# Packed-attention kernel: the products with v ahead of the next batch's first scores, two buffers for the packed values, the scale's parts moved

### Which function is being tuned?

```python
def sm_attn(qq, kk, vv):                       # scores, softmax over keys, product with values
    s = scale * np.matmul(qq, kk.transpose(0, 1, 3, 2))
    s = s - np.max(s, axis=-1, keepdims=True)
    a = np.exp(s)
    a = a / (np.sum(a, axis=-1, keepdims=True) + 1e-09)
    return np.matmul(a, vv)
p_packed = sm_attn(p, k, v)                    # 32 packed rows attend to 576 keys
out = sm_attn(q, p_packed, p_packed)           # 576 queries attend to the 32 packed rows
# batch 8, heads 8, seq 576, head_dim 64; x = out as (4608, 512)
rms = np.sqrt(np.mean(x * x, axis=-1, keepdims=True) + 1e-06)
xn = x / rms * rms_g
g = xn @ w_gate                                # 512 x 1536
val = xn @ w_val
x = (g * sigmoid(g) * val) @ w_out
h = x @ w_in                                   # 512 x 2048
return (h * sigmoid(1.702 * h)) @ w_out2
```

### What does the change do?

In each step PE does `p1(b + 1)` first, then `s1(b + 2)`, then `tp(b + 1)`, and only then the last `turn`. DVE does `front_pk` before `front_max`, ACT `front_pkT` before `front_exp`. `pk` and `pkg` have two buffers with a semaphore each. The total of squares and its mean move to the end part of step 5, the reciprocal to the end part of step 6, refine and scale from GpSimd to VectorE at the start of step 7, and both splits to step 7. The copy of the first folded chunk's low part moves to the end of step 6.

```diff
...
         self.ss_up, self.mean_done, self.root_done = sem("ss_up"), sem("mean_done"), sem("root_done")
         self.chain, self.scaled, self.a_hi, self.a_lo = sem("chain"), sem("scaled"), sem("a_hi"), sem("a_lo")
         self.a_stored = [sem("a_stored0"), sem("a_stored1")]
-        self.pk_stored, self.pkg_stored = sem("pk_stored"), sem("pkg_stored")
+        self.pk_stored = [sem("pk_stored0"), sem("pk_stored1")]
+        self.pkg_stored = [sem("pkg_stored0"), sem("pkg_stored1")]
         self.y_stored = sem("y_stored")
 
 
...
     (q0, k0, v0, a1, a1T, lT, p_sb, pk, pkT, pkg) = s.map.row(
         s.map.THIRD, ("q0", [P, G, S], F32), ("k0", [P, G, S], F32), ("v0", [P, NC, G * P], F32),
         ("a1", [P, NE, S], F32), ("a1T", [P, NC, NE * P], F32), ("lT", [P, NE, S], F32),
-        ("p_sb", [P, 2, G, NP], F32), ("pk", [P, NE, D], F32), ("pkT", [P, G, NP], F32), ("pkg", [P, G, NP], F32))
+        ("p_sb", [P, 2, G, NP], F32), ("pk", [P, 2, NE, D], F32), ("pkT", [P, G, NP], F32),
+        ("pkg", [P, 2, G, NP], F32))
 
     k1, = s.map.row(s.map.SECOND, ("k1", [P, G, S], F32))
     v1, = s.map.row(s.map.SECOND + 16 * KB, ("v1", [P, NC, G * P], F32))
...
 
         def store_pk(b):
             sp.wait_ge(pk_done, b + 1)
-            sp.dma_start(pkd[b, :, :, :], pk[:, :, :]).then_inc(s.pk_stored, 16)
+            sp.dma_start(pkd[b, :, :, :], pk[:, b % 2, :, :]).then_inc(s.pk_stored[b % 2], 16)
             sp.wait_ge(pkg_done, b + 1)
-            sp.dma_start(pkgd[b, :, :, :], pkg[:, :, :]).then_inc(s.pkg_stored, 16)
+            sp.dma_start(pkgd[b, :, :, :], pkg[:, b % 2, :, :]).then_inc(s.pkg_stored[b % 2], 16)
 
         def store_aT(b):
             sp.wait_ge(aT_done, NU * b + NU)
...
         step(1)
 
         sp.wait_ge(s.a_stored[0], 16)
-        sp.wait_ge(s.pk_stored, 16)
-        sp.wait_ge(s.pkg_stored, 16)
+        sp.wait_ge(s.pk_stored[0], 16)
+        sp.wait_ge(s.pkg_stored[0], 16)
         sp.dma_start(s.a_raw[:, 0, :, :], aTd[0, :, :, 0:HALF]).then_inc(s.a_in[0], 16)
         sp.dma_start(s.a_raw[:, 1, :, :], aTd[0, :, :, HALF:S]).then_inc(s.a_in[1], 16)
         sp.dma_start(s.pk_c[:, :, :], pkd[0, :, :, :]).then_inc(s.pk_in, 16)
...
         def front_pkg(b):
             pool.wait_ge(s.gain_in, 16)
             pool.wait_ge(pkT_done, b + 1)
-            if b >= 1:
-                pool.wait_ge(s.pkg_stored, 16 * b)
-            nc.gpsimd.tensor_tensor(pkg[:, :, :], pkT[:, :, :], s.gain[:, :].unsqueeze(2).broadcast_to([P, G, NP]),
+            if b >= 2:
+                pool.wait_ge(s.pkg_stored[b % 2], uses(b) - 16)
+            nc.gpsimd.tensor_tensor(pkg[:, b % 2, :, :], pkT[:, :, :], s.gain[:, :].unsqueeze(2).broadcast_to([P, G, NP]),
                                     ALU.mult).then_inc(pkg_done, 1)
 
         def quotient(b, j):
...
 
         front_pkg(0)
         for b in range(B):
-            if b == SCALE0_AT:
-                scale.refine(pool, nc.gpsimd, 0)
-                scale.scale(pool, nc.gpsimd, 0, 0)
+            if b == B - 1:
+                scale.split_lo(pool, 0, 0)
             for j in range(NU):
                 quotient(b, j)
             if b + 1 < B:
                 front_pkg(b + 1)
-            if b == SCALE0_AT:
-                scale.split_lo(pool, 0, 0)
             if b in X0_AT:
                 pair = X0_AT[b][0] // 2
                 scale.add(pool, 0, pair)
...
             back_copy(b, 1)
             if b >= 1:
                 copy_aT(act, b - 1, 1, ps[T2_BANKS[1]])
+            if b == B - 1:
+                scale.split_hi(act, 0, 0)
             if b + 1 < B:
                 front_a1T(b + 1, 1)
                 front_a1T(b + 1, 2)
...
                 chunk_hi(M0_AT[b])
             back_exp(b, 0)
             back_exp(b, 1)
+            if b + 1 < B:
+                front_pkT(b + 1)
             if b + 2 < B:
                 front_exp(b + 2)
             if b in X0_AT:
...
             if b == B - 2:
                 chunk_hi(M0_AT[b])
             if b + 1 < B:
-                front_pkT(b + 1)
                 copy_aT(act, b, 0, ps[T2_BANKS[0]])
             back_exp(b, 2)
             if b in X0_AT:
                 square(X0_AT[b][1])
             if b == SUM0_AT:
                 scale.root(act, 0)
-            if b == SCALE0_AT:
-                scale.split_hi(act, 0, 0)
 
         def chunk_hi(c):
             for e in range(NE):
...
         def front_pk(b):
             dve.wait_ge(p1_done, b + 1)
             dve.wait_ge(inv1_done, b + 1)
-            if b >= 1:
-                dve.wait_ge(s.pk_stored, 16 * b)
+            if b >= 2:
+                dve.wait_ge(s.pk_stored[b % 2], uses(b) - 16)
             src = ps[PK_BANK][:, 0:NE * D].rearrange("p (e n) -> p e n", n=D)
-            nc.vector.tensor_tensor(pk[:, :, :], src, inv1[:, :].unsqueeze(2).broadcast_to([P, NE, D]),
+            nc.vector.tensor_tensor(pk[:, b % 2, :, :], src, inv1[:, :].unsqueeze(2).broadcast_to([P, NE, D]),
                                     ALU.mult).then_inc(pk_done, 1)
 
         def back_sub(b, j):
...
                 folded.lo(dve, 0, c, e, M0_BANKS[c][e])
 
         def step(b):
-            if b == SUM0_AT:
-                scale.mean(dve, 0, ps[SS0_BANK])
             if b + 1 < B:
                 front_inverse(b + 1)
-            if b == SCALE0_AT:
-                scale.inverse(dve, 0)
+            if b == B - 1:
+                scale.refine(dve, nc.vector, 0)
+                scale.scale(dve, nc.vector, 0, 0)
             back_sub(b, 0)
             back_sub(b, 1)
             if b == B - 1:
                 chunk_lo(M0_AT[b])
             back_sum(b, 0)
+            if b + 1 < B:
+                front_pk(b + 1)
             if b + 2 < B:
                 front_max(b + 2)
-            if b == B - 2:
-                chunk_lo(M0_AT[b])
-            if b + 1 < B:
-                front_pk(b + 1)
+            if b == SUM0_AT:
+                scale.mean(dve, 0, ps[SS0_BANK])
+            if b == SCALE0_AT:
+                scale.inverse(dve, 0)
             back_sub(b, 2)
             back_sum(b, 1)
             back_sum(b, 2)
+            if b == B - 2:
+                chunk_lo(M0_AT[b])
 
         front_max(0)
         front_inverse(0)
...
 
         def tp(b):
             pe.wait_ge(pk_done, b + 1)
-            nc.tensor.transpose(ps[PK_BANK][:, 0:P], pk[:, :, :].rearrange("p e n -> p (e n)"),
+            nc.tensor.transpose(ps[PK_BANK][:, 0:P], pk[:, b % 2, :, :].rearrange("p e n -> p (e n)"),
                                 ident[:, :]).then_inc(tp_done, 1)
 
         def s2(b, half):
...
 
             pe.wait_ge(exp1_done, min(NE * b + 2 * NE, NE * B))
             s2(b, 0)
-            if b == SUM0_AT:
-                scale.total(pe, 0, ps[SS0_BANK])
             if b + 1 < B:
                 t1(b + 1, 0)
             pe.wait_ge(lT_done, 2 * b + 1)
...
                 t1(b + 1, 1)
                 t1_rest()
             pe.wait_ge(lT_done, 2 * b + 2)
-            if b == SUM0_AT:
+            if b == SCALE0_AT:
                 pe.wait_ge(s.mean_done, 1)
             turn(b, 1)
             if b >= 1:
                 pe.wait_ge(aT_done, NU * b - NU + 2)
                 transpose_a2(pe, b - 1, 2, ps[T2_BANKS[2]])
+            if b + 1 < B:
+                p1(b + 1)
             if b + 2 < B:
-                pe.wait_ge(a1T_done, 3 * b + 6)
                 s1(b + 2)
+            if b + 1 < B:
+                tp(b + 1)
+            if b == SUM0_AT:
+
+                pe.wait_ge(sub2_done, NU * b + 2)
+                scale.total(pe, 0, ps[SS0_BANK])
             if b in M0_AT:
                 pe.wait_ge(s.pkg_in, 16)
                 if b + 1 < B:
...
                 pe.wait_ge(aT_done, NU * b)
             turn(b, 2)
             if b + 1 < B:
-                p1(b + 1)
                 if b in X0_AT:
                     pe.wait_ge(s.a_in[0], 16)
                     pe.wait_ge(s.pk_in, 16)
 
                     pe.wait_ge(sub2_done, NU * b + 2)
                     x(X0_AT[b][0])
-                tp(b + 1)
                 transpose_a2(pe, b, 0, ps[T2_BANKS[0]])
                 if b in X0_AT:
                     x(X0_AT[b][1])
...
                         sp.wait_ge(rest_lo, f - 3)
                     if f == 10:
 
-                        sp.wait_ge(s.pk_stored, 16 * B)
-                        sp.wait_ge(s.pkg_stored, 16 * B)
+                        for turn in range(2):
+                            sp.wait_ge(s.pk_stored[turn], 8 * B)
+                            sp.wait_ge(s.pkg_stored[turn], 8 * B)
                     sp.dma_start(stage[:, f % 4, :], w_out[f, :, :]).then_inc(rest_in[f % 4], 16)
             elif not (last and h == 0):
                 store_y(sp, i - 1)
```

### What does the profiler show before the change?

How to read it: one execution, slowest core, us unless ns; L and a number is a source line. 1 busy time by engine, 2 the same in 40 slices (tenths; PEclk the granted TensorE clock), 3 DMA queues, 4 the chain that set the end, 5 groups by cost and what they waited for, 6 DMA issues and landing times.

```text
span 1621.0 us, 26446 instructions
## 1 busy us (share of the span) xinstructions
PE 1575.3 (97%) x10520; PEld 1331.8 (82%) x10520; DVE 537.2 (33%) x992; ACT 590.6 (36%) x1172; POOL 516.4 (32%) x523
## 2 busy tenths in 40 slices
PE   6778999999999999999999999999999999999999
PEld 3446989898989898898988888888888888888887
DVE  3665444545454444444421212121121212121211
ACT  4555444444444444445433222222222223232322
POOL 1235433332323332334556222222222323222221
PEclk8879999999999999999999999999999999999999
DMA  9963100000000000011221101001010101010000
GB/s 373 360 246 119 47 26 23 26 22 17 15 22 25 22 18 22 25 48 48 87 93 52 53 0 40 12 0 52 0 52 0 52 0 52 0 52 0 26 0 26
DMA packets 40754, 87.23 MB, mean 54 GB/s; under 512 B 3072, under 2 KB 20480, under 8 KB 36864
## 3 DMA queue, kind: packets, MB, share of 16 engines
q1 hardware_dynamic: 40704, 86.52, 15.4%
HBM read 61.87 MB, written 24.64 MB: 53 GB/s over the span
## 4 chain that ended last, share of the span: by engine, by line
PE 54%; issue 28%; POOL 10%; DVE 3%; DMA 2%; ACT 1%; SPq 1%; POOLq 0%; DVEq 0%
PE ps L1065 19%; PE ps L1078 18%; POOL h_part L1226 9%; PE ps L1312 5%; PE ps L1320 5%; PE ps L219 3%; DMA pkd<-pk 2%; PE ps L128 1%; POOL x_part L262 1%; PE ps L684 1%; PE ps L743 0%; PE ps L153 0%; PE ps L754 0%; PE ps L710 0%; DVE sum L636 0%
## 5 line engine op out<-in xcount | busy, mean ns | idle before, releaser
L1065 PEld LDWEIGHTS ps<-h_part,w_rest 128*128 128x128 f32 x2304 | 313.4, 188 | 51.8 <-issue 50.0
L1226 POOL TENSOR_TENSOR h_part<-hid,h_part 128x512 fp32r<-128x512 f32 x144 | 188.6, 1310 | 521.8 <-ACT h_part L1249 521.8
L1065 PE MATMUL ps<-h_part,w_rest 128*128 128x288 f32 x2304 | 345.6, 299 | 0.0
L1078 PE MATMUL ps<-a_part,m_part 128*128 128x288 f32 x2304 | 337.2, 295 | 8.0 <-DVE hid L1032 5.1
L1078 PEld LDWEIGHTS ps<-a_part,m_part 128*128 128x128 f32 x2304 | 314.6, 188 | 12.6 <-DVE hid L1032 7.0
L1280 DVE TENSOR_TENSOR hid<-hid,ps 128x512 f32<-128x512 f32 x144 | 99.0, 688 | 615.9 <-ACT hid L1243 615.9
L947 POOL TENSOR_TENSOR h_part<-hid,h_part 128x288 fp32r<-128x288 f32 x192 | 158.2, 824 | 435.1 <-ACT h_part L987 435.1
L1243 ACT ACTIVATE hid<-ps 128x512 f32<-128x512 f32 x144 | 86.1, 598 | 419.6 <-PE ps L1312 419.6
L1032 DVE TENSOR_TENSOR hid<-hid,ps 128x288 f32<-128x288 f32 x192 | 86.5, 451 | 290.9 <-ACT hid L985 290.7
L987 ACT ACTIVATE h_part<-hid 128x288 fp32r<-128x288 f32 x192 | 85.3, 444 | 209.5 <-DVE hid L1035 209.5
L1320 PE MATMUL ps<-w_third,h_part 128*128 128x512 f32 x648 | 155.4, 391 | 0.8
(11 more groups left out here) (98 smaller groups left out, 1225.8 us busy)
## 6 DMA issues: line engine op xcount, KB each, us to landing
k<-kT SPq DMA_DIRECT2D x8, 1152.0 KB, 11.3
q<-qT SPq DMA_DIRECT2D x8, 1152.0 KB, 9.5
yT<-y_out SPq DMA_DIRECT2D x16, 576.0 KB, 3.1
x_raw<-yT SPq DMA_DIRECT2D x9, 1024.0 KB, 6.8
v<-v SPq DMA_DIRECT2D x8, 1024.0 KB, 11.6
stage<-w SPq DMA_DIRECT2D x32, 256.0 KB, 3.2
out<-o_out SPq DMA_DIRECT2D x8, 1024.0 KB, 5.0
w_gv<-w_gv SPq DMA_DIRECT2D x6, 1024.0 KB, 8.7
```

Of the source, the lines that this page charges most:

```text
L1065: last = nc.tensor.matmul(y_ps[:, k, 0:N], w_rest[:, f, at:at + P], h_part[:, f % R, h, 0:N], start=(f == 0 and j == 0), stop=(f == F - 1 ...
L1078: last = nc.tensor.matmul(bank, s.m_part[:, c, w, Q, at:at + P], s.a_part[:, h, a, Q, 0:N], start=(Q == 0 and j == 0), stop=(Q == NQ - 1 a ...
L1226: nc.gpsimd.tensor_tensor(h_part[:, f % R, 1, :], hid[:, f % R, :], h_part[:, f % R, 0, :].bitcast(F32), ALU.subtract).then_inc(h_lo, 1)
```

### What were the times without the change?

| | |
|---|---|
| median of 3 runs | 1622.16 us (1620.43 to 1622.53) |
| the profiled execution | 1622.98 us, span 1621.0 us |
| PE busy over the span | 1575.3 us (97%) |
| DVE, ACT, POOL busy | 33%, 36%, 32% |
| PE busy in 60 to 80 us | 13.70 of 20 us |
| PE busy in 100 to 120 us | 15.22 of 20 us |
| PE busy from 160 us on in the windows read (to 320 us) | all of it |
| first product of the first MLP | at 121.47 us |
| granted PE clock in 20 to 40, 40 to 60, 60 to 80 us | 0.74, 1.00, 0.74 |

### What happened to the run time?

About level: a run takes 0.31% less time than it did.

| | median, us | ratio to before | 95% interval |
|---|---|---|---|
| before (9 runs) | 1620.43 | | |
| after (9 runs) | 1615.29 | 0.9969 | 0.9955 to 0.9983 |
| after, in another comparison (8 runs) | 1615.35 | 0.9970 | 0.9959 to 0.9981 |

The change makes the kernel about 5 us (0.3%) faster. The forecast was 1614 us within 1609 to 1619.5. Single executions of either kernel scatter by several us (before 1616.4 to 1622.59, after 1611.39 to 1618.14), so the two profiled ones differ by more than the medians: spans 1621.0 and 1613.2 us, 7.8 us. The first product of the first MLP starts at 121.47 us before and 113.90 us after, and from there to the end both take the same time (1499.5 and 1499.3 us). All of the difference lies in attention.

What follows compares the result with a forecast made beforehand. PE is busy throughout behind attention; inside attention, chains between engines and single waits pace the steps. Gains of 5.8, 1.4, 4.9 and 1.0 less 3.5 and 1.4 give 8.2 us: 1614 us, between 1609 and 1619.5 us.

Steps and rivals of the forecast that it cites:

- the new order: Attention steps: first scores follow the 1.73 us products with v, delaying maxima and exponentials; cost 0.7 us a step, 3.5 us.
- the moved scale: Step 5: PE no longer held 3.73 us for GpSimd's sum of squares; gain about 4.9 us.
- The second buffer for the packed values: Attention: waits for the store of the batch before go, 5.83 us in step 3 and 1.36 us in step 0.
- fuller last steps: Last attention steps: refine and scale on VectorE and the folded product behind `tp` cost about 1.4 us.
- 1 us of gain in step 4 from fewer pauses: Attention, step 4: fewer pauses may keep the granted clock up, worth about 1 us.
- The rival in which the transfers set the pace: Attention: the 5.83 us return as a wait for v or k; kernel ends at 1624 us; slower given 0.06.

### Why was the prediction right, and where it was wrong?

The sign and the time held: 1614 us forecast, 1615.3 us measured. The gains were put too low and so was the cost of the new order, and the two errors cancelled. Steps are counted from one step's second scores to the next one's; a granted clock of 1.00 is the full clock, 2.4 GHz, and 0.50 its lower level, 1.2 GHz. Gains in us are worked out from the ratios to the kernel before, each measured beside it.

**The main cause.** The kernel is 5 us faster because PE no longer waits in attention for the store of the packed values and for GpSimd's sum of squares. With the two buffers and the moved scale but the old order the kernel took 0.9906 of before, 15.2 us less. The new order of the products with v and the first scores takes 10 of these 15 us back (0.9969 with all three).

**The second buffer for the packed values** was put at 7.2 us, the two waits for the store of the batch before. Alone it gave 9.6 us (0.9941 of before). The store of 64 KB landed 9.8 us (median) after its issue, while the DMA engines were busy with loads, and one buffer made VectorE and then PE wait for it. The prediction saw this right. What it left out is that PE starts slow after such a wait: step 1 went from 11.50 us at a granted clock of 0.79 to 9.78 us at 1.00, with no wait of its own removed.

**The moved scale** was put at 4.9 us for PE's wait for GpSimd's sum in step 5, less a share of 1.4 us for fuller last steps. Alone it gave 6.3 us. Step 5 went from 15.78 us at 0.78 to 9.79 us at 1.00, and step 6 lost 1.8 us; step 7, where VectorE now refines the scale, grew from 8.00 to 8.92 us.

**The new order** was put at 0.7 us a step for five steps, 3.5 us, and this is the term that was mis-sized. It cost 10 us with two buffers (0.9969 against 0.9906 of before) and 8.8 us with one (1.0015 against 0.9961). The delay itself was read rightly: from the first of the two products to the next step's second scores an undisturbed step took 4.92 us before and 5.65 us after, 0.73 us more. The 10 us have two parts:

- **The clock, about 5.5 us, which the prediction left out.** The later exponentials leave PE idle for 1.3 to 2.0 us in steps 0 to 5, where the old order left one longer pause, 0.3 to 1.0 us, in front of the transpose of the packed values. In the profile after the granted clock then fell to the lower level for part of each of steps 2 to 6 (0.86 to 0.88 over the step), and the stretch from the second scores to the products with v grew from 4.9 us to 6.0 to 6.5 us in steps 2 to 5. With eight unused transposes in the pause the clock stayed at 1.00 in steps 1 to 6, the stretch was 4.95 us again, and the kernel took 0.9936 of before instead of 0.9970, although PE did more. Step 6 belongs here too: it took 13.48 us against 11.81 with the old order, but 11.96 us with the pauses ahead of it filled. The folded product there now stands behind a transpose that waits for VectorE, and that place by itself costs 0.15 us, not 1.7. The prediction counted 1 us of gain in step 4 from fewer pauses. With the old order step 4 did gain 1.25 us (11.81 to 10.56); with the new one it grew to 12.50 us. The Trainium skill says in "TensorE: Matmul & The Clock Gate", section "HAM oscillation — how this bites in real kernels", that waits between bursts of matmuls can send the clock down so that each next burst starts slow. Its example is a wait for a DMA of about 3 to 5 us; this trace shows the same after waits of 1.3 to 2.0 us for another engine, though not after each of them.
- **The delay itself, about 4.9 us.** This is what the new order still costs with the clock held up (0.9936 against 0.9906). It is there in six steps and not five, and in steps 1 to 5 it came to 0.80 to 1.11 us each. In steps 1 and 3 the products with v and the first scores also took 0.4 us longer than the 2.70 us of most steps; why is open.

**The rival in which the transfers set the pace** (1624 us, if the wait for the store came back as a wait for v or k) did not happen. The DMA engines were busy at 1.01 to 1.05 up to 94.92 us in the fastest kernel, whose steps are the shortest, and no engine waited for a load of q, k or v.

**The size of the whole**: forecast 8.2 us, measured 5. The gains were 15.2 instead of about 12, the order's cost 10 instead of 3.5. That the time came within 1.3 us of the forecast is luck twice over: the two errors ran against each other, and the kernel before took 1620.43 us beside the change and not the 1622.16 us that the forecast started from, which hid 1.7 of the 3.1 us by which the gain fell short.

### What carries over to other kernels?

When PE is the engine that the end hangs on but not full, read the granted clock beside every wait: two waits of 7.2 us taken away here gave a third more than their length, and an order that delayed each step by just under 1 us cost twice that, the other half through the clock. Price a reordering by which result the next stage waits for last: the packed values had only 0.2 us to win by coming first, while the scores, which VectorE and ScalarE need for the next step, had 0.9 us of slack and were moved by 1.7 us. Time the parts of a change by themselves before keeping all of them; here buffers and scale without the order are 15 us faster than before and the whole change only 5.

### What did the runs show of the hardware?

- Eight extra 128x128 transposes in each of steps 0 to 5 (1.04 us of PE time each time) made the kernel faster, 0.9936 of before against 0.9970 (1611.3 and 1615.35 us), by keeping the granted clock at 1.00. The same four transposes of `t1` take 0.66 us at the high clock and 1.11 us at the low one, the second scores 0.72 and 1.21 us.
- The place of the fill decides: put behind a product that waits for ScalarE, in steps 3 and 4, the eight transposes took 1.62 and 1.57 us, held up the second scores, and the kernel took 1615.62 us.
- Whether the clock falls differs from one execution to the next: of steps 1 to 6 it fell in 2 to 6 in one profile of the changed kernel (step 2 at 0.86, 12.09 us) and only in 3, 5 and 6 in the other (step 2 at 1.00, 11.52 us), after pauses of about the same length. This fits the spread of single executions, 1611.39 to 1618.14 us, which the kernel with the old order, two buffers and the moved scale does not have (1605.45 to 1607.42 us, 4 runs).
- A DMA share of 1.0 does not by itself mean that loads are waited for: for 70 us the engines were that busy and PE waited for none of the loads of q, k or v. In such a stretch small stores were slow to land, 9.8 to 15.2 us for 64 KB.
- The block of the products with v and the first scores mostly took 2.70 us in the new order, but in some steps 2.83 to 3.64 us with the granted clock at 1.00. Why was not tried.
